# Attention steps of two batches times 64 tokens on quarter arrays of TensorE

## What was changed

A step now takes 64 tokens of each of two batches, side by side on the 128 columns of the token axis, and two groups of batches take turns instead of four batches. For the second batch of a step the two heads of a pair are swapped on the partitions. Every matmul of scores, of both parts of `y`, and of the state update becomes two with half the columns, each on a quarter of the array (64 rows by 64 columns), where scores and the state part of `y` used half the rows with 128 moving columns, and the others half the columns. The two parts of `y` for the two batches lie in two banks, and the state update lies in the second part of the two banks of the scores, with waits that keep the two apart. The masked copy has half the elements per partition, the state and its sum have twice as many. VectorE now does the masked copy and the sum before the backward scan; ScalarE copies the own row early and both diagonals before the copy of `ktT`; TensorE starts a step with the scores and ends it with the own row. A store of `x` becomes two. The state update is made for 22 steps instead of 20. `w_out` is allocated with the weights, below `w_in`; when it is loaded stays as it was. The token numbers in the routing tables follow the new layout.

```diff
+SUB = 64
+GROUPS = B // 2
+HALVES = PT // SUB
+WB = HALVES * PAIRS
+WF = WB * (SUB + 1)
+LINKED = STEPS - GROUPS
+def rows_of(head, half):
+    at = HP * (head if half == 0 else 1 - head)
+    return slice(at, at + HP)
+def tokens_of(half):
+    return slice(half * SUB, half * SUB + SUB)
...
+        self.w_out = [ctx.enter_context(nc.sbuf_tensor("w_out" + n, [128, H2, DM], F32R)) for n in ("_hi", "_lo")]
         self.w_in = [ctx.enter_context(nc.sbuf_tensor("w_in" + n, [128, KC * F2], F32R)) for n in ("_hi", "_lo")]
...
# VectorE, one step: fade, over, rt as before (65 instead of 129 columns a block), then
                 if prev := stage(1):
...
                     dve.wait_ge(scores_ready, n + 1)
+                    wait(dve, dS_ready, min(n, LINKED))
                     dve.wait_ge(diag_ready, n + 1)
-                    dve.copy_predicated(aT[:, b % 2].rearrange("p h a t -> p (h a) t"),
-                                        earlier[:, :].unsqueeze(1).to_broadcast([PT, H, PT]),
-                                        ps[:, 0:2].rearrange("p h a t -> p (h a) t")).then_inc(masked, 1)
+                    dve.copy_predicated(aT[:, b % 2], earlier[:, :].unsqueeze(1).unsqueeze(1).to_broadcast([PT, 2, PAIRS, SUB]),
+                                        scores).then_inc(masked, 1)
...
-                    dve.tensor_tensor(total[:, b % 2], dS_ps, state[:, b, :, 0:D], ALU.add).then_inc(total_ready, 1)
+                    dve.tensor_tensor(total[:, b % 2], dS_both, state[:, n % GROUPS, :, :, 0:D], ALU.add).then_inc(total_ready, 1)
+                if now:
...
+                    dve.tensor_tensor_scan(grow[:, ::-1], w[b][:, 1:WF + 1][:, ::-1], finish[:, ::-1], 0.0,
+                                           ALU.mult, ALU.add).then_inc(grow_ready, 1)
+                    dve.wait_ge(grow_ready, n + 1)
+                    dve.tensor_tensor(kt[:, b]..., k[b]..., grown[:, :, 1:SUB + 1], ALU.mult).then_inc(qk_ready, 1)
...
# ScalarE
-                    last = act.activation(aT[:, b % 2, h, a, :], ident[:, :], ACT.Copy, scale=own[:, b % 2, a, h:h + 1])
+                    last = act.activation(aT[:, b % 2, h, a, :], folded[:, :], ACT.Copy, scale=own[:, b % 2, a, h:h + 1])
...
                 act.wait_ge(y_ready, n + 1)
-                act.activation(xT[:, b % 2], y_ps, ACT.Copy).then_inc(xT_ready, 1)
+                act.wait_ge(row_ready, min(n + 4, STEPS))
+                act.activation(xT[:, b % 2].rearrange("p a (h t) -> p h a t", h=HALVES),
+                               y_both.rearrange("p h (a t) -> p h a t", a=PAIRS), ACT.Copy).then_inc(xT_ready, 1)
...
# TensorE, one step, in the new order
+                    wait(pe, masked, n)
+                    wait(pe, total_ready, min(n - 1, LINKED))
+                    for a in range(PAIRS):
+                        for half in range(HALVES):
+                            for h in range(2):
+                                part, tokens = rows_of(h, half), tokens_of(half)
+                                last = pe.matmul(scores[tokens, h, a, :], kt[part, b, a, tokens], rt[part, b, a, tokens],
+                                                 start=True, stop=True, skip_group_check=True)
+                    last.then_inc(scores_ready, 1)
...
+                                last = pe.matmul(y_ps[half][rows_of(h, 0), a, :], state[part, n % GROUPS, half, a, :],
+                                          rt[part, b, a, tokens_of(half)], start=(a == 0), stop=True, skip_group_check=True)
...
+                    pe.wait_ge(scores_ready, n + 2)
...
+                                last = pe.matmul(dS_both[part, half, a, :], ktT[tokens, b % 2, a, part],
+                                                 v[tokens, b, a, h * D:h * D + D],
+                                                 start=True, stop=True, skip_group_check=True)
...
# then the transposes of kt and pick, as before, then
+                                last = pe.matmul(y_ps[half][HP * h:HP * h + D, a, :], v[tokens, b, a, h * D:h * D + D],
+                                                 aT[tokens, b % 2, h, a, :], start=False, stop=True, skip_group_check=True)
...
+                if now:
+                    send_row(now[0] + 2)
# send_row: two times four matmuls of 64 columns instead of four of 128
```

More of the change, by code:

```diff
@@ L96, in attention @@
         fade = sb("fade", [128, B, WF])
-        faded = [fade[:, b, :].rearrange("p (a t) -> p a t", a=PAIRS) for b in range(B)]
+        faded = [fade[:, b, :].rearrange("p (a t) -> p a t", a=WB) for b in range(B)]
         grow = sb("grow", [128, WF])
-        grown = grow[:, :].rearrange("p (a t) -> p a t", a=PAIRS)
+        grown = grow[:, :].rearrange("p (a t) -> p a t", a=WB)
         rt = sb("rt", [128, B, PAIRS, PT])
@@ L104, in attention @@
         own = sb("own", [PT, 2, PAIRS, 2])
-        aT = sb("aT", [PT, 2, 2, PAIRS, PT])
+        aT = sb("aT", [PT, 2, 2, PAIRS, SUB])
         xT = sb("xT", [128, 2, PAIRS, PT])
         x = sb("x", [PT, B, H, D])
-        state = sb("state", [128, B, PAIRS, HP])
-        total = sb("total", [128, 2, PAIRS, D])
+        state = sb("state", [128, GROUPS, HALVES, PAIRS, HP])
+        total = sb("total", [128, 2, HALVES, PAIRS, D])
         above = sb("above", [PT, PT])
-        earlier = sb("earlier", [PT, PT], I32)
-        u = sb("u", [128, PAIRS, HP])
+        earlier = sb("earlier", [PT, SUB], I32)
+        folded = sb("folded", [PT, SUB])
+        u = sb("u", [128, HALVES, PAIRS, HP])
         own_row = sb("own_row", [128, PT])
@@ L120, in bank @@
             return ps[:, i].rearrange("p a t -> p (a t)")[:, 0:PAIRS * width].rearrange("p (a n) -> p a n", a=PAIRS)
-        ktT_ps, y_ps, dS_ps, x_ps = ps[:, 2], ps[:, 3], bank(4, D), bank(5, PICK)
+        ktT_ps, x_ps = ps[:, 2], bank(5, PICK)
+        BANK = PAIRS * 128
+        scores = ps[:, 0:2].rearrange("p h a t -> p h (a t)")[:, :, 0:PAIRS * SUB].rearrange("p h (a t) -> p h a t", a=PAIRS)
+        y_ps = [bank(i, SUB) for i in (3, 4)]
+        y_both = ps[:, 3:5].rearrange("p i a t -> p i (a t)")[:, :, 0:PAIRS * SUB]
+        dS_both = ps[:, 0:2].rearrange("p i a t -> p i (a t)")[:, :, PAIRS * SUB:PAIRS * (SUB + D)].rearrange(
+            "p i (a n) -> p i a n", a=PAIRS)
         x_bank, free_bank = (ps[:, i].rearrange("p a t -> p (a t)") for i in (5, 2))
@@ L125, in attention @@
                   for z in (x_bank, free_bank)]
-        own_row_ps = ps[:, 4].rearrange("p a t -> p (a t)")[:, PAIRS * D:PAIRS * D + PT]
+        own_row_ps = ps[:, 4].rearrange("p a t -> p (a t)")[:, PAIRS * SUB:PAIRS * SUB + PT]
         last_x_ps = bank(2, PICK)
         consts = ps[:, 6:8].rearrange("p i a t -> p (i a t)")
-        begin, finish = consts[:, 0:WF], consts[:, 2 * PAIRS * PT - WF:2 * PAIRS * PT]
-        begin_at, finish_at = (z.rearrange("p (a t) -> p a t", a=PAIRS) for z in (begin, finish))
+        begin, finish = consts[:, 0:WF], consts[:, 2 * BANK - WF:2 * BANK]
+        begin_at, finish_at = (x.rearrange("p (a t) -> p a t", a=WB) for x in (begin, finish))
         wrk_in = [sem(f"wrk_in{i}") for i in range(B)]
@@ L170, in step @@
                     n, b, c = prev
-                    wait(sp, dS_ready, n - B + 1)
+                    wait(sp, y_ready, n - B + 1)
                     sp.dma_start(v[:, b].rearrange("p a e -> p (a e)"), io["v"][n]).then_inc(v_in[b], 16)
@@ L181, in step @@
                     sp.wait_ge(x_copied, n + 1)
-                    sp.dma_start(x_rows[c, b], x[:, b].rearrange("p h e -> p (h e)")).then_inc(x_stored[b], 16)
+                    for half in range(HALVES):
+                        sp.dma_start(x_rows[n // GROUPS, n % GROUPS, half],
+                                     x[tokens_of(half), b].rearrange("p h e -> p (h e)")).then_inc(x_stored[b], 16)
             pipelined(B + 1, step)
@@ L187, in _ @@
             pool.memset(above[:, :], 1.0).then_inc(above_set, 1)
-            pool.memset(state[:, :, :, :], 0.0).then_inc(state_ready, B)
+            pool.memset(state[:, :, :, :, :], 0.0).then_inc(state_ready, GROUPS)
             pool.wait_ge(above_set, 1)
@@ L206, in step @@
                         times_rk(0)
+                        times_rk(1)
                     pool.wait_ge(qk_ready, n + 1)
-                    if n + 1 < STEPS:
-                        times_rk(n + 1)
+                    if n + 2 < STEPS:
+                        times_rk(n + 2)
                     if b >= 2:
                         weights.lo_half(pool, weights.w_in, c, b - 2)
-                if (old := stage(2)) and old[2] < CHUNKS - 1:
+                if (old := stage(2)) and old[0] < LINKED:
                     n, b, c = old
+                    ends_at = faded[b][:, :, SUB:SUB + 1].rearrange("p (a h) t -> p h a t", a=PAIRS)
                     pool.wait_ge(total_ready, n + 1)
-                    pool.tensor_tensor(state[:, b, :, 0:D], total[:, b % 2],
```

(147 more changed lines are left out.)

30 lines of the change are left out of this document (15 added, 15 removed).

## What the kernel has to compute

```python
B, H, S, D = 4, 8, 768, 48
state = zeros((B, H, D, D))
for t in range(S):
    kt, vt, rt, wt = k[:, :, t], v[:, :, t], r[:, :, t], w[:, :, t]
    cur = einsum('bhd,bhe->bhde', u[None] * kt, vt)
    y[:, :, t] = einsum('bhd,bhde->bhe', rt, state + cur)
    state = wt[:, :, :, None] * state + einsum('bhd,bhe->bhde', kt, vt)
x = y.transpose(0, 2, 1, 3).reshape(3072, 384)
# then: logits = x @ w_gate; tokens to experts by the sorted logits;
#       relu(x @ w1[e]) @ w2[e]; h = x @ w_in; (h * clip(h + 3, 0, 6) / 6) @ w_out
```

## Baseline

| | before |
|---|---|
| median of three runs | 846.2 us |
| profiled execution, its own time | 846.4 us |
| span of the profiled execution | 844.7 us |
| PE busy | 791.2 us (94%) |
| DVE busy | 590.7 us (70%) |
| ACT busy | 354.2 us (42%) |
| POOL busy | 290.9 us (34%) |
| mean granted TensorE clock | 0.973 |

### Its profile

One profiled execution on the slowest core, in us unless ns is written; L12 is line 12 of the kernel. 1 busy time (PEld: TensorE's weight loads), 2 busy tenths in 40 slices (PEclk: granted clock), 3 DMA queues, 4 the chain that ended last, 5 costly groups with the idle time before them and its releaser, 6 DMA issues.

```text
span 844.7 us, 17496 instructions
## 1 busy us (share of the span) xinstructions
PE 791.2 (94%) x6242; PEld 754.6 (89%) x6242; DVE 590.7 (70%) x1125; ACT 354.2 (42%) x783; POOL 290.9 (34%) x305
## 2 busy tenths in 40 slices
PE   5999999239999999999999999999999999999996
PEld 4999987128899999999999999999999999999996
DVE  7999998787688658756866676677667766873211
ACT  4888886014434333423352334234423432343332
POOL 4344442002455313611351245035403531362133
PEclk9999999559999999999999999999999999999998
DMA  8566661024223101300230032012201210131000
GB/s 303 204 239 229 232 236 62 19 79 154 71 76 103 53 0 50 121 35 0 74 102 28 0 107 88 9 50 72 83 0 50 88 67 0 50 102 54 1 1 29
DMA packets 22407, 70.15 MB, mean 83 GB/s; under 512 B 2912, under 2 KB 9312, under 8 KB 22368
## 3 DMA queue, kind: packets, MB, share of 16 engines
q1 hardware_dynamic: 19296, 60.18, 20.5%
q0 software_dynamic: 3072, 9.44, 3.4%
HBM read 60.17 MB, written 9.44 MB: 82 GB/s over the span
## 4 chain that ended last, share of the span: by engine, by line
PE 73%; DVE 6%; issue 1%; POOL 1%; DMA 0%; ACT 0%; POOLq 0%; DVEq 0%; ACTq 0%
PE ps L1082 24%; PE ps L1086 23%; PE ps L1083 23%; PE ps L1043 1%; DVE at_q L844 1%; PE ps L1074 1%; DVE at_q L933 1%; PE ps L1065 0%; DMA rows<-x_rows,gather_ids 0%; DVE got L902 0%; POOL out L744 0%; POOL act_lo L730 0%; POOL w_out_lo L708 0%; DVE slot_add L905 0%; DVE cuts L841 0%
## 5 line engine op out<-in xcount | busy, mean ns | idle before, releaser
L730 POOL TENSOR_TENSOR act_lo<-gate,act_hi 128x384 fp32r<-128x384 f32 x128 | 152.7, 1193 | 348.4 <-ACT act_hi L799 348.1
L794 ACT ACTIVATE gate<-ps,three 128x384 f32<-128x384 f32 x128 | 74.5, 582 | 229.3 <-PE ps L1086 184.6
L1000 DVE SCALAR_TENSOR_TENSOR gate<-gate,ps 128x384 f32<-128x384 f32 x128 | 70.5, 552 | 95.8 <-ACT gate L794 93.1
L1082 PE MATMUL ps<-yT_hi,w_in_hi 128*128 128x384 f32 x384 | 133.4, 347 | 0.8 <-DVE gate L1000 0.8
L1082 PE MATMUL ps<-w_out_hi,act_hi 128*128 128x384 f32 x384 | 129.8, 338 | 0.0
L1083 PE MATMUL ps<-yT_hi,w_in_lo 128*128 128x384 f32 x384 | 129.4, 337 | 0.0
L1083 PE MATMUL ps<-w_out_lo,act_hi 128*128 128x384 f32 x384 | 128.5, 335 | 0.0
L1086 PE MATMUL ps<-yT_lo,w_in_hi 128*128 128x384 f32 x384 | 88.5, 338 | 0.0
L1086 PE MATMUL ps<-w_out_hi,act_lo 128*128 128x384 f32 x384 | 88.2, 337 | 0.1
L780 ACT ACTIVATE act_hi<-ps 128x384 fp32r<-128x384 f32 x64 | 31.5, 492 | 134.1 <-PE ps L1086 133.1
L984 DVE SCALAR_TENSOR_TENSOR act_lo<-ps,act_hi 128x384 fp32r<-128x384 f32 x64 | 35.5, 555 | 72.6 <-ACT act_hi L780 72.6
(11 more groups left out here) (182 smaller groups left out, 1547.6 us busy)
## 6 DMA issues: line engine op xcount, KB each, us to landing
raw<-in_w SPq DMA_DIRECT2D x48, 512.0 KB, 3.3
attn_wrk<-in_wrk SPq DMA_DIRECT2D x24, 770.5 KB, 4.5
attn_v<-in_v SPq DMA_DIRECT2D x24, 192.0 KB, 4.5
x_rows<-attn_x SPq DMA_DIRECT2D x24, 192.0 KB, 1.9
raw<-in_w_in SPq DMA_DIRECT2D x6, 512.0 KB, 5.3
raw<-in_w_out SPq DMA_DIRECT2D x6, 512.0 KB, 3.7
rows<-x_rows,gather_ids POOLq DMA_INDIRECT x24, 3.1
out<-rows,scatter_ids POOLq DMA_INDIRECT x24, 2.6
```

The lines of the kernel that those rows point to most:

```text
L730: pool.tensor_tensor(act[1][:, (H1 + g) % 3, :], gate[:, g % 2, :], act[0][:, (H1 + g) % 3, :].bitcast(F32), ALU.subtract).then_inc(g_lo, 1)
L794: act_.activation(gate[:, g % 2, :], mid[g % 2], ACT.Relu, bias=three[:, 0:1]).then_inc(gate_relu, 1)
L1000: dve.scalar_tensor_tensor(gate[:, g % 2, :], gate[:, g % 2, :], 6.0, mid[g % 2], ALU.min, ALU.mult).then_inc(gate_ready, 1)
L1082: pe.matmul(out_, weights_hi, data_hi, start=start, stop=False)
```

## Measured

Change in run time: +2.4%.

The changed kernel takes 867.3 us (median of four runs, 864.9 to 869.25) against 846.8 us before: a ratio of 1.0239 with a 95% interval of 1.0205 to 1.0273. It is slower by about 20 us, where 842.0 us had been forecast. The profiled execution took 864.9 us, its span is 863.2 us.

What follows compares the result with a forecast made beforehand. The attention's longest loop of waits, through ScalarE's diagonals, was to set 5.5 us a step: about 0.16 us gained, 3.7 over 23 steps, plus 0.5 from the drain, against 844.7 us. Predicted 842.0 us, range 836.5 to 852.0.

Steps and rivals of the forecast that it cites:

- quarters overlap in the array: TensorE in the attention: quarter-array matmuls run side by side, so sixteen half-size matmuls take 0.62 us.
- VectorE would have about 4.9 us of work a step: VectorE in the attention: masked copy halves, sum grows to about 0.56, so 5.38 us a step falls to about 4.9.
- the eight diagonals shrink to about 2.0 us: ScalarE's eight diagonals in each attention step: 2.5 us before, about 2.0 us after.
- TensorE has slack once the quarters overlap: TensorE in the attention: four matmul groups take 2.5 us a step instead of about 3.3, leaving the engine slack.
- The way to slower that had been named: Array takes quarters at 16 per 0.60 us; TensorE fills 6.9 us a step, kernel near 875 us; slower overall 0.27.
- The loops of waits: Attention step: masked copy to `kt` and back 5.3 us; through ScalarE's diagonals 11.0 us for two steps, 5.5 a step.
- the loop through ScalarE's diagonals: ScalarE starts the next diagonals only after TensorE's own row; longest loop, 11.0 us for two steps.
- The gain behind the last step: End of the attention: a shorter drain after the last step saves 0.5 us.

## Looking back

### Why the prediction was wrong

The main cause of the outcome: TensorE ran out of instructions. The change cuts its matmuls into quarters, and with them doubles the instructions of four groups; four steps now pass five blocks of 256 instructions, 320 a step. In the changed kernel TensorE stood still at block borders, always at the same remainder by 256, in the middle of matmuls for which the profile shows no wait: sixteen stops, 20.0 us in sum, where the kernel lost about 20. With half as many instructions in these four groups for the same columns, and every wait as changed, the kernel took 842.3 us instead of 867.3; with half as many instructions and half as many columns again 842.9 (a single run); with all instructions but the data loads cut to 64 elements per partition from the fifth step on 841.7. The kernel before with the same small loads stayed where it was (848.0 us, beside 846.9 without the cut). In that run of the changed kernel with small loads VectorE's idle time ahead of the masked copy, which follows the new order of waits, was 9.4 us instead of 30.9, so most of it had been the shadow of TensorE's stops. That supply is the cause is shown by these runs; how the loss divides between the stops themselves, the half clock behind them (in the changed kernel some groups took 0.97 us instead of 0.59) and the waits that both shifted was not separated. The stretches at half clock lasted 20.5 us in sum; half of that, about 10 us, is the most that the clock can have cost, as an estimate.

Point by point:

- That quarters overlap in the array was right: 32 half-size loads with their matmuls take 0.56 us where 0.62 was forecast. The Trainium skill, "TensorEngine Tiling (Array Packing)", section "Tiling Modes", says that tiles execute loads and matmuls in parallel; this trace agrees, with that 0.56 us.
- That VectorE would have about 4.9 us of work a step was right: the masked copy fell from 1.36 to 0.74 us, the sum grew from 0.36 to 0.54, and in the run with half the instructions VectorE was busy in 76.48 of 80 us at steps of about 5.2, so 5.0 a step. That the eight diagonals shrink to about 2.0 us was right too (2.01).
- That TensorE has slack once the quarters overlap was the step that failed. It took the engine's time to be the sum of its groups plus waits, with each group free to start when its operands are there. The supply of instructions was not in the sum, which is to put it at nothing: a block of 256 instructions comes as one packet of 16,384 bytes while the one before it runs. In the changed kernel that took, from the border passed to the end of the stop, 2.97 us (median) until the packet starts, 0.94 us for the packet and about 1.4 us until TensorE goes on: 5.3 us for 256 instructions. At 320 instructions a step this makes 6.6 us a step, as an estimate; measured were 6.40 on average. The kernel before needed a block only every 8.4 us, and never waited for one.
- The way to slower that had been named, instructions that the array itself takes no faster than the state update's 16 in 0.60 us, did not happen; the limit lay ahead of the array, in the supply.
- The loops of waits were put at 5.5 us a step. Where the instructions come in time the steps take 5.2 us (median, half the instructions) and 5.3 us (small loads), with VectorE busy in 76.48 and 73.40 of 80 us, so the loop through ScalarE's diagonals was sized somewhat too long. The gain behind the last step had been put at 0.5 us; from the last `kt` to the routing it went from 16.6 us before to 13.8 us after.
- So the forecast time of 842.0 us is what the changed order reaches when TensorE is supplied, by 841.7 to 842.9 us in three runs. That the number fits is luck in part. With the small loads the first two `kt`, the product that VectorE makes once a step, lay 7.24 us apart instead of 3.80, a loss that no term of the forecast has; each later step gained about 0.26 us on average (5.31 instead of 5.57) and not 0.16, and the part behind the last `kt` gained about 2.7 us and not 0.5. Each of those three runs leaves something out of the work, and a kernel with all of it and a better supply was not tried.

The Trainium skill, "Runtime: NRT & Kernel Launch", section "Instruction fetch mechanics", says that engines refill their instruction memory in blocks of 16 KiB, 256 instructions. The trace agrees: packets of 16,384 bytes, stops 256 instructions apart. It also says that crossing a block's border is mostly hidden; that holds for the kernel before, and not for this one, with stops of up to 2.8 us.

### What to carry to other kernels

Count the instructions of an engine per unit of time before cutting its work into smaller pieces: a matmul in fp32 is here two loads and two matmul instructions, and tiles that run side by side still need an instruction each. In straight-line code with large data loads in flight, 256 instructions in less than about 5 us were more than the queue delivered on average (TensorE passed a block every 5.1 us in the changed kernel). Fewer and wider instructions, or fewer bytes moved at that time, would be the places to look; here both were tried only in forms that leave something out of the work. A wait whose releaser is "issue" in the middle of a group of equal instructions, repeated at equal instruction counts, is how such a shortage looks in a profile.

### What the runs showed of the hardware

- An instruction packet's start depends on the data traffic: 2.97 us (median) after a block border with the full loads, about 1.1 us with the cut ones. In the kernel before the same cut took it from about 1.6 to 0.5 us. The traffic is not all: with the loads in full (mean DMA share 0.70) but half the instructions it was about 2.2 us. The packet is small beside the loads (16 KB against 772.5 KB), and the trace shows only when it starts, not what it stood behind.
- Blocks are not fetched far ahead: in the changed kernel the packet that a stop waited for had each time started after the previous border, 1.6 to 4.5 us after it, and in all six traces no packet of the attention started more than 1.8 us ahead of that border. That fits an engine that works on one block while one more is fetched; when a block is asked for, the trace does not show.
- The granted clock fell to half (1.2 of 2.4 GHz) in six stretches of the changed attention; in the kernel before it stayed at full speed up to 150 us, with TensorE busy without a break from 20 to 100 us. They came while TensorE had stops: one begins at 41.4 us, behind the stop that ended at 41.09, another at 99.5, behind the one that ended at 97.75. The stop need not be one of instructions: with the small loads a stretch at half clock began at 18.5 us, behind a wait of 1.96 us for `kt`. In the run with half the instructions TensorE was hardly busier (65.13 of 80 us, against 63.60), and the clock stayed at 1.00 from 20 to 100 us.
